# GpSimd's two 1024-column operations of a pair, each written as two operations of 512 columns

## The edit

Each of the two GpSimd operations of a pair is written as two operations, on columns 0 to 511 and on columns 512 to 1023. The waits stand before the first of the two, and the semaphore is raised by the second. The function `quotient_lo_halves` of the second-to-last pair is unchanged.

```diff
             def denominator(n):
                 pool.wait_ge(s_slope, n + 1)
-                nc.gpsimd.tensor_tensor(den_of(n)[:, :], den_of(n)[:, :], rec_of(n)[:, :], ALU.mult).then_inc(s_den, 1)
+                for cols in (slice(0, COLS), slice(COLS, 2 * COLS)):
+                    last = nc.gpsimd.tensor_tensor(den_of(n)[:, cols], den_of(n)[:, cols], rec_of(n)[:, cols], ALU.mult)
+                last.then_inc(s_den, 1)
 
             def quotient_lo(n):
                 pool.wait_ge(s_res, n + 1)
                 wait(pool, s_acc2, n - 1)
-                nc.gpsimd.tensor_tensor(lo2[n % 2][:, :], den_of(n)[:, :], rec_of(n)[:, :], ALU.mult).then_inc(s_lo2, 1)
+                for cols in (slice(0, COLS), slice(COLS, 2 * COLS)):
+                    last = nc.gpsimd.tensor_tensor(lo2[n % 2][:, cols], den_of(n)[:, cols], rec_of(n)[:, cols], ALU.mult)
+                last.then_inc(s_lo2, 1)
```

## What the kernel has to compute

```python
# conv: out[b,s,h,g] = sum_k softmax(weight)[h,k] * x_pad[b,s+k,h,g]     B=2, S=4096, D=192, K=7
x = attn_out.reshape(B * S, D)
h = x @ moe_w_in                       # 192 -> 2048
x = np.maximum(0.01 * h, h) @ moe_w_out
h = x @ moe2_w_in                      # 192 -> 2048
P = a[0] + a[1]*h + a[2]*h**2 + a[3]*h**3
Q = 1.0 + np.abs(b[0])*np.abs(h) + np.abs(b[1])*h**2
out = (P / (Q + 1e-06)) @ moe2_w_out
```

## Where the time went without the edit

| | before |
|---|---|
| time, median of 3 (lowest to highest) | 1231.12 us (1229.51 to 1233.17) |
| profiled execution: its time / its span | 1232.38 us / 1230.7 us |
| mean granted TensorE clock | 0.997 |
| PE busy | 1201.0 us (98%), 10548 instructions |
| DVE busy | 1136.7 us (92%), 911 instructions |
| ACT busy | 1048.1 us (85%), 1056 instructions |
| POOL busy | 616.0 us (50%), 270 instructions |
| L425 (denominator), 128x1024, x123 | 296.4 us busy, mean 2410 ns |
| L430 (low quotient), 128x1024, x122 | 293.2 us busy, mean 2403 ns |
| shares of the chain that ended last | PE 56%, DVE 25%, ACT 8%, POOL 6%, issue 4% |

### Its profile

One profiled execution on the slowest core, in us unless ns is written; L12 is line 12 of the kernel. 1 busy time (PEld: TensorE's weight loads), 2 busy tenths in 40 slices (PEclk: granted clock), 3 DMA queues, 4 the chain that ended last, 5 costly groups with the idle time before them and its releaser, 6 DMA issues.

```text
span 1230.7 us, 24636 instructions
## 1 busy us (share of the span) xinstructions
PE 1201.0 (98%) x10548; PEld 994.1 (81%) x10548; DVE 1136.7 (92%) x911; ACT 1048.1 (85%) x1056; POOL 616.0 (50%) x270
## 2 busy tenths in 40 slices
PE   9999999999999999999999999999999999999877
PEld 7887888878878787887878978788887878878666
DVE  7689999999999999999999999999999999999998
ACT  7788988889888888988888888888888888888876
POOL 0045554545455455454545545455554545545565
PEclk9999999999999999999999999999999999999989
DMA  9200000000000000000000000000000000000000
GB/s 221 61 15 1 1 28 2 28 2 1 28 1 28 1 26 2 2 28 1 28 2 1 28 1 28 1 12 17 2 28 1 28 2 1 14 1 15 1 1 26
DMA packets 24185, 21.99 MB, mean 18 GB/s; under 512 B 1715, under 2 KB 22797, under 8 KB 24077
## 3 DMA queue, kind: packets, MB, share of 16 engines
q1 hardware_dynamic: 23933, 20.32, 6.1%
q10 hardware_dynamic: 144, 0.10, 0.0%
HBM read 14.12 MB, written 6.29 MB: 17 GB/s over the span
## 4 chain that ended last, share of the span: by engine, by line
PE 56%; DVE 25%; ACT 8%; POOL 6%; issue 4%; DMA 0%; SPq 0%; DVEq 0%; POOLq 0%; ACTq 0%
PE acc L1112 25%; PE h L1048 22%; DVE hi L768 5%; DVE den L780 5%; DVE den L774 4%; DVE pol L786 3%; DVE pol L788 3%; POOL den L425 3%; POOL lo L430 3%; ACT rec L526 3%; ACT rec L532 3%; PE h L943 2%; PE h L1025 2%; DVE lo L794 1%; ACT hi L585 1%
## 5 line engine op out<-in xcount | busy, mean ns | idle before, releaser
L1048 PE MATMUL h<-xs,wa 64*128 64x512 f32 x3944 | 545.0, 389 | 1.7 <-DVE pol L788 1.2
L425 POOL TENSOR_TENSOR den<-den,rec 128x1024 f32<-128x1024 f32 x123 | 296.4, 2410 | 449.7 <-ACT den L514 449.7
L1048 PEld LDWEIGHTS h<-xs,wa 64*128 64x128 f32 x3944 | 392.1, 184 | 85.2 <-DVE pol L788 8.2
L1112 PE MATMUL acc<-hi,wb 64*128 64x512 f32 x2784 | 424.1, 391 | 0.2 <-DVE xs L755 0.2
L430 POOL TENSOR_TENSOR lo<-den,rec 128x1024 fp32r<-128x1024 f32 x122 | 293.2, 2403 | 141.6 <-DVE den L780 141.6
L1112 PEld LDWEIGHTS acc<-hi,wb 64*128 64x128 f32 x2784 | 261.5, 185 | 45.7 <-issue 0.6
L1112 PE MATMUL acc<-lo,wb 64*128 64x512 f32 x1856 | 288.3, 387 | 0.0
L768 DVE SCALAR_TENSOR_TENSOR hi<-pol,coef_a,rec 128x1024 fp32r<-128x1024 f32 x118 | 226.4, 1919 | 35.2 <-issue 18.8
L1112 PEld LDWEIGHTS acc<-lo,wb 64*128 64x128 f32 x1856 | 177.1, 184 | 34.4
L780 DVE SCALAR_TENSOR_TENSOR den<-pol,coef_a,den 128x1024 f32<-128x1024 f32 x118 | 190.1, 1611 | 0.0
L526 ACT ACTIVATE rec<-den,one 128x1024 f32<-128x1024 f32 x123 | 141.4, 1150 | 40.6 <-POOL den L425 40.6
(11 more groups left out here) (150 smaller groups left out, 783.7 us busy)
## 6 DMA issues: line engine op xcount, KB each, us to landing
out<-out_tok SPq DMA_DIRECT2D x15, 384.0 KB, 2.8
spare<-in_x SPq DMA_DIRECT2D x16, 247.5 KB
rec<-in_moe_w_out SPq DMA_DIRECT2D x4, 384.0 KB, 9.5
spare<-in_x SPq DMA_DIRECT2D x16, 82.5 KB
spare<-in_x SPq DMA_DIRECT2D x16, 78.0 KB
pol<-in_moe_w_out SPq DMA_DIRECT2D x3, 384.0 KB, 9.9
den<-in_moe_w_in SPq DMA_DIRECT2D x2, 512.0 KB, 9.6
rec<-in_moe_w_in SPq DMA_DIRECT2D x4, 256.0 KB, 9.1
```

The source lines that it names most:

```text
L425: nc.gpsimd.tensor_tensor(den_of(n)[:, :], den_of(n)[:, :], rec_of(n)[:, :], ALU.mult).then_inc(s_den, 1)
L1048: return T.matmul(dst[:, half, :], wa[m][here, (0, 1, 0, 2, 3)[j], f * P:(f + 1) * P], x_part, start=(j == 0 and rows == half), stop=(j == ...
L1112: return T.matmul(acc[m][:, bank, :], w, g[here, half * COLS:(half + 1) * COLS], start=start and j in (0, 6), stop=pair0 % STEPS == STEPS ...
```

## A guess before measuring

The prediction took TensorE to bound the kernel between the start and the tail. It summed 1231.1 + 0.7 (longer GpSimd operations in the tail) - 1.0 (VectorE entering at seams) to about 1230.8 us, range 1226 to 1236 us.

## Timing with the edit

Change in run time: +0.61%.

The changed kernel takes 1237.93 us (median of 6 executions, 1236.21 to 1242.97) against 1231.45 us (6 executions, 1229.51 to 1233.45) on the same chip: ratio 1.0061, 95% interval 1.0043 to 1.0080. It is slower by 6.5 us, the difference of the medians (the ratio is not exactly their quotient). The executions of one kernel spread with the granted clock: the changed one took 1236.21 us at a mean clock of 1.000 and 1242.97 us at 0.991. Lowest against lowest it is slower by 6.7 us.

A forecast was written before the change was run, and what follows sets the result against it.

The forecast's parts named there:

- What makes GpSimd's result some tenths later is absorbed there: Between start and tail, TensorE bounds the kernel, so GpSimd's added 27 us of busy time lies nearly all off the path.
- The extra time itself, 0.11 us an operation: Two halves take 2.52 us instead of 2.41; about six GpSimd operations on the tail's chain make 0.7 us slower.
- The gain at the tail's beginning: VectorE gets in between halves at three or four places on the chain, worth up to 4 us; 1 us counted.
- The strongest way to the other side: Second halves pushed back 1.2 us by VectorE, denominators late, VectorE bounds some blocks: some 6 us, 1237 us; chance 0.2.

## Looking back

### Why the prediction was wrong

**The main cause.** A GpSimd operation of 512 columns took 1.26 to 1.27 us and one of 1024 columns 2.41 us, so two halves took 2.54 to 2.56 us, 0.13 to 0.15 us more. This longer time cost 0.61 us in every block of eight pairs (512 tokens), 8 us by the tail. The evidence: split in two but with 58 columns left out, so that the two pieces took 2.42 us together, the kernel lost 0.03 us a block instead of 0.61, with TensorE's waits row by row as before.

**"What makes GpSimd's result some tenths later is absorbed there": this step failed.** It was read from shares over a stretch: TensorE busy 397.2 of 400 us, GpSimd 206. A busy TensorE says that no wait is long; it does not say that there is slack before the next one. In the kernel before, between 137 and 1095 us, TensorE's weight loads already waited for VectorE's third polynomial operation 19 times, and 12 times before a convolution for `leaky_lo` (VectorE's low part of network 1's activation), 17.5 us together. With the change the waits for the polynomial rose to 41, `leaky_lo` was late before up projections 15 times instead of once, and all waits rose from 29.0 to 37.9 us. GpSimd's idle half was no slack: its operations begin when VectorE's or ScalarE's result comes, and others wait for their end.

**By which way the time reaches TensorE stays open.** There are two candidates. ScalarE waits for the denominator, and its waits for it between 137 and 1095 us rose from 35.7 to 45.8 us. VectorE's operations with two SBUF operands stand behind GpSimd, and in many pairs the high quotient took 2.43 us instead of 2.28; but in the mean these operations did not grow (high quotient 1.91 us before and 1.88 after, residue 1.60 and 1.61), since others came at a better moment. The denominators alone in halves lost 0.32 us a block, the low quotients alone 0.36.

**The extra time itself, 0.11 us an operation, was about right** (0.13 to 0.15 us measured). The sum charged it only in six operations of the tail, 0.7 us, and left out the 110 pairs before it, which lost 8 us.

**The gain at the tail's beginning was foreseen, but it came mostly by another way, and the sum had it too small.** It was said that VectorE may get in between the halves, at three or four places worth up to 4 us, and 1 us was counted. In the changed kernel VectorE got in at a seam there once: the high quotient took 1.31 us instead of 2.37, and the pushed-back half then held the next operation for 2.21 us instead of 1.23. What gave time back was the order. Three VectorE operations had begun 0.3 to 1.0 us behind a denominator and taken 3.31, 2.63 and 2.51 us; now they began 0.3 to 1.8 us ahead of it and took 1.28, 1.23 and 1.23 us. The first of them, with the denominator that now stood behind it:

```profile
1161.10 1.28 DVE L784 SCALAR_TENSOR_TENSOR den<-pol,coef_a,den 128x1024 f32<-128x1024 f32 x1
1161.41 3.39 POOL L426 TENSOR_TENSOR den<-den,rec 128x512 f32<-128x512 f32 x2 [1.42 <-ACT den L518]
```

A new idle time of 0.84 us of VectorE stood against this. The tail gave back 3.4 us between pairs 118 and 122, and later lost some 0.7 us again. With the denominators alone in halves the foreseen way did occur: the first of the three got in at the seam and took 2.20 us instead of 3.31.

**The strongest way to the other side named nearly the right time, 1237 us, by a cause that is only a part; that the number fits is luck.** It had the second halves pushed back behind VectorE, and so late denominators. Between 137 and 1095 us no denominator was pushed back, and 13 of 103 low quotients were, one in each block, where the input is transposed. There the changed kernel shows, by the timelines of GpSimd, VectorE and TensorE:

```profile
632.59 3.53 POOL L433 TENSOR_TENSOR lo<-den,rec 128x512 fp32r<-128x512 f32 x2 [1.31 <-DVE den L784]
...
633.65 1.32 DVE L772 SCALAR_TENSOR_TENSOR hi<-pol,coef_a,rec 128x1024 fp32r<-128x1024 f32 x1
...
636.16 0.74 PE L1116 MATMUL acc<-lo,wb 64*128 64x512 f32 x4 [0.35 <-POOL lo L433]
```

VectorE enters at the seam, the two halves take 3.53 us instead of 2.56, and TensorE waits 0.35 us for the low quotient. Between the two starts of |h| that enclose this wait (634.21 and 646.20 us) the changed kernel loses 0.10 us in the mean of the blocks, of the block's 0.61; the step before it loses 0.24 us, and why was not found. With the low quotient alone split at column 256, where nothing is pushed back, the same step lost 0.15 us. So the push by itself is cheap. With the low quotient alone split at column 896, so that its end was pushed back in most pairs, the kernel took 1229.33 us, ratio 0.9988.

**Balance of the profiled executions:** +8.1 us by pair 118, -3.4 by pair 122, about +1 to the end, 5.6 us. The spans show 3.7 us, since the kernel before happened to lose 1.9 us to a lower granted clock in its profiled execution. The medians show 6.5 us, with an interval of 5.3 to 9.9.

### What to carry to other kernels

An engine that is half idle can still be on the chain in every step: before calling its time absorbed, look at what waits for its end, and count the waits that TensorE already has for other engines, however short. Their number warns; their sum was no price here. Cutting an operation in two costs the second one's fixed time in every step, and here 0.13 us on two operations cost 0.6 us in a block of eight pairs while the same amount less gave back 0.09. A seam can help only where another engine stands waiting when it comes, and what the tail gave back here came in part without one. Halves in the tail alone were not tried.

### What the runs showed of the hardware

GpSimd and VectorE take turns, by the instruction. A VectorE operation with two SBUF operands that arrives during a GpSimd operation stands until that one ends: 3.31 us instead of 1.28 when it came 0.3 us after a denominator. One with an operand in PSUM is not held: the polynomial's last operation took 1.28 to 1.29 us beside denominators. The Trainium skill says so in "SBUF — State Buffer", section "Who interferes with whom": a VectorE instruction with two SBUF inputs contends with a GpSimd instruction that reads SBUF, and the one that comes second blocks until the first is over. This case's traces agree, in both orders: the second piece of a low quotient stood behind VectorE too, and the two took 3.53 us instead of 2.56.

GpSimd lets VectorE in some 0.2 us before its recorded end. An operation of VectorE that needs 1.28 us alone and arrived 1.21 us after the start of a 2.41 us low quotient took 2.28 us, so it was let in at about 2.21 us, by estimate. In the same way the first of two halves, recorded as 1.3 us, let in at about 1.10 us an operation that arrived at 1.06 and took 1.32.

What we had not expected is how narrow the gap between two GpSimd operations is that follow at once, the second recorded as starting at 1.25 to 1.27 us. With the seam at column 512, the high quotients that arrived up to 1.18 us after the start got in (those at 1.12 to 1.18, with the low quotients alone in halves, took 1.28 us, and the second half 2.3 us), and those that arrived at 1.20 to 1.22 us were held 2.40 to 2.44 us, to the end of the second half. This fits a rule, not tested by itself, that whoever comes first goes first, with the second half coming some 0.05 to 0.08 us before its recorded start. With the seam at column 896 one that arrived at 1.21 us got in and took 2.00 us.
